# Routing matmuls of full 128 x 128 size, a one-hot table stored tile by tile, and a new order of loads and of the last units

**Profiler page.** The page is one execution under the profiler, slowest core; times in us unless marked ns, Lnnn a source line. Parts: engine busy times, 40 slices in busy tenths (PEclk is TensorE's granted clock), DMA queues, the critical chain, the costliest instruction groups (busy, mean ns, idle before and its releaser), DMA issues.

```text
span 1043.9 us, 15452 instructions
## 1 busy us (share of the span) xinstructions
PE 1000.2 (96%) x6058; PEld 800.1 (77%) x6058; DVE 519.7 (50%) x1084; ACT 295.2 (28%) x525; POOL 216.3 (21%) x189
## 2 busy tenths in 40 slices
PE   5869999999999999999999999999699999999996
PEld 4647777777777777777777777777589989998996
DVE  4445665665656646436546555565253443344320
ACT  3233333333333345201010101010144444444421
POOL 4111211220112100000000000000144355435521
PEclk9989999999999999999999999999899999999999
DMA  9753555565564456946565656563343565456500
GB/s 328 285 193 142 193 208 207 190 213 200 204 222 173 178 186 223 336 162 212 182 222 176 208 185 216 185 213 101 131 136 117 167 199 169 133 171 197 173 35 30
DMA packets 73847, 193.01 MB, mean 185 GB/s; under 512 B 9264, under 2 KB 9520, under 8 KB 73264
## 3 DMA queue, kind: packets, MB, share of 16 engines
q1 hardware_dynamic: 69936, 179.44, 49.8%
q0 software_dynamic: 3840, 12.59, 3.7%
HBM read 129.08 MB, written 62.91 MB: 184 GB/s over the span
## 4 chain that ended last, share of the span: by engine, by line
PE 90%; DMA 5%; DVE 2%; SPq 1%; issue 1%; ACT 0%; POOL 0%; POOLq 0%; DVEq 0%
PE bank L863 26%; PE bank L774 25%; PE bank L897 13%; PE bank L912 13%; DMA staging<-in_w_in 3%; PE bank L743 2%; PE bank L674 2%; PE bank L706 2%; PE bank L801 2%; PE bank L699 1%; PE bank L876 1%; PE bank L826 1%; PE bank L685 1%; SPq L347 1%; DMA kin<-in_k 1%
## 5 line engine op out<-in xcount | busy, mean ns | idle before, releaser
L774 PE MATMUL bank<-x,wi_hi 128*128 128x512 f32 x768 | 247.2, 403 | 4.5 <-ACT u_sb L566 2.5
L774 PEld LDWEIGHTS bank<-x,wi_hi 128*128 128x128 f32 x768 | 139.8, 189 | 56.9 <-ACT u_sb L566 21.6
L522 POOL TENSOR_TENSOR w_lo<-w_raw,w_hi 128x512 fp32r<-128x512 f32 x72 | 93.2, 1303 | 315.2 <-ACT w_hi L624 315.0
L774 PE MATMUL bank<-x,wi_lo 128*128 128x512 f32 x384 | 151.1, 394 | 0.0
L964 DVE SCALAR_TENSOR_TENSOR u_sb<-u_sb,sc_s 128x512 f32<-128x512 f32 x96 | 79.7, 830 | 139.7 <-ACT u_sb L566 139.5
L863 PE MATMUL bank<-wo_b,g_back 128*128 128x512 f32 x576 | 148.7, 405 | 0.0
L624 ACT ACTIVATE w_hi<-w_raw 128x512 fp32r<-128x512 f32 x128 | 76.2, 636 | 164.3 <-DMA w_raw<-in_w 163.9
L863 PEld LDWEIGHTS bank<-wo_b,g_back 128*128 128x128 f32 x576 | 104.8, 190 | 21.6 <-issue 0.8
L566 ACT ACTIVATE u_sb<-bank 128x512 f32<-128x512 f32 x96 | 57.3, 597 | 216.6 <-PE bank L774 209.2
L1199 DVE TENSOR_TENSOR w_lo<-w_raw,w_hi 128x512 fp32r<-128x512 f32 x56 | 60.1, 1073 | 67.1 <-ACT w_hi L624 66.8
L897 PE MATMUL bank<-xg_hi,w_hi 128*128 128x384 f32 x256 | 86.7, 339 | 1.5 <-issue 1.5
(11 more groups left out here) (161 smaller groups left out, 1221.3 us busy)
## 6 DMA issues: line engine op xcount, KB each, us to landing
g_rows<-g_sb SPq DMA_DIRECT2D x96, 512.0 KB, 2.9
g_back<-g_rows SPq DMA_DIRECT2D x96, 512.0 KB, 3.4
w_raw<-in_w SPq DMA_DIRECT2D x128, 256.0 KB, 3.6
x_rows<-x SPq DMA_DIRECT2D x24, 256.0 KB, 4.4
kT<-in_k_turned SPq DMA_DIRECT2D x22, 256.0 KB, 3.5
qT<-in_q_turned SPq DMA_DIRECT2D x22, 256.0 KB, 3.8
kin<-in_k SPq DMA_DIRECT2D x22, 256.0 KB, 4.4
vin<-in_v SPq DMA_DIRECT2D x22, 256.0 KB, 4.6
```

The lines of the kernel that those rows point to most:

```text
L522: pool.tensor_tensor(low, w_raw[:, (p * E_PIECES + n) % RAW, :], high.bitcast(F32), ALU.subtract).then_inc(w1_lo_done, 1)
L774: last = pe.matmul(up[i % 2][:, :], w[:, t, fs], x[:, half, t, :], start=(t == 0 and n_ == 0), stop=(t == DT - 1 and n_ == 2))
```

**Starting point.**

| | before |
|---|---|
| time, median of 3 runs | 1046.79 us (1046.55 to 1047.78) |
| the profiled execution | 1045.84 us |
| its span | 1043.9 us |
| TensorE busy | 1000.2 us, 96% |
| VectorE busy | 519.7 us |
| TensorE busy in 560 to 600, and in 720 to 745 | 40.00 of 40.00 us, 25.00 of 25.00 us |
| TensorE busy in 745 to 760 | 4.56 of 15.00 us, granted clock 0.66 |
| one `spread` on VectorE (128x3072, bfloat16) | 1.76 us |
| the three last scatters on GpSimd start at | 1036.17, 1037.45, 1038.72 us |

**Computes.**

```python
h = x @ w_in                                   # x: 3072 x 512, w_in: 512 x 2048
x = (s * np.maximum(h, 0.0) ** 2 + b) @ w_out  # 2048 x 512

logits = x @ w_gate                            # 3072 x 8
for idx in np.argsort(-logits.flatten()):      # best (token, expert) pair first
    tok, e = idx // 8, idx % 8
    if assigned[tok] < 0 and counts[e] < 384:
        assigned[tok] = e
        counts[e] += 1
for e in range(8):
    mask = assigned == e
    out[mask] = np.maximum(x[mask] @ w1[e], 0.0) @ w2[e]
```

**Modification.** The count matmul always has 2 x 64 columns of weights, the vote matmul always 128 partitions (its weights `unit16` are zero beyond the ways of the pass, and `full16` is zeroed once). The table `here` is stored as tile by position instead of position by tile, it is compared against a 128-element `iota16` that is repeated over the tiles, and it is filled in two halves in two passes. A round takes 53 units instead of 51, and the last three routing steps stand closer together. The SyncE queue waits for the first gather before it loads the weights of the second expert. The last expert does its last six down units in the order of the token tiles.

```diff
-SPAN = [2 ** n for n in BITS]
+SPAN = P // 2
-ROUND_AT, ROUND = 14, 51
-COUNT_AT, VOTE_AT = [0, 6, 14, 21, 26, 32], [3, 10, 17, 23, 28, 34]
-LIST_AT, RANK_AT, OWNED_AT = 35, 38, 43
+ROUND_AT, ROUND = 14, 53
+COUNT_AT, VOTE_AT = [0, 6, 14, 22, 28, 34], [3, 10, 18, 25, 30, 36]
+LIST_AT, RANK_AT, OWNED_AT = 37, 40, 45
...
-ROUTE[_at + RANK_AT + 7] = ("rank", EXPERTS - 1, 0)
-ROUTE[_at + RANK_AT + 13] = ("list", EXPERTS - 2, 0)
+ROUTE[_at + RANK_AT + 5] = ("rank", EXPERTS - 1, 0)
+ROUTE[_at + RANK_AT + 10] = ("list", EXPERTS - 2, 0)
...
+LAST_UNITS = UNITS[:-2 * CT] + [("down", f, t) for t in range(CT) for f in (EF - 2, EF - 1)]
...
-        here, rows16 = put("here", [P, P, TILES], BF16), put("rows16", [P, P, TILES], BF16)
-        over16 = put("over16", [P, TILES * WIDEST], BF16)
+        here, iota16 = put("here", [P, TILES, P], BF16), put("iota16", [P, P], BF16)
+        over16 = put("over16", [P, TILES, SPAN], BF16)
...
+            for j in range(CT):
+                sp.wait_ge(gathered[j], 16)
             for p in range(1, EXPERTS):
                 e = expert_number(p)
...
+            pool.memset(unit16[:, :, :], 0.0).then_inc(units_filled, 1)
+            pool.wait_ge(units_filled, 1)
             for k_ in range(PASSES):
-                pool.memset(unit16[:, k_, :], UNIT[k_]).then_inc(units_filled, 1)
+                pool.memset(unit16[0:WAYS[k_], k_, :], UNIT[k_]).then_inc(units_filled, 1)
...
-                    last = pe.matmul(count_ps[0:2 * wide, :], over16[:, t * wide:(t + 2) * wide],
+                    last = pe.matmul(count_ps, over16[:, t:t + 2, :].rearrange("p t w -> p (t w)"),
                                      chosen16[:, t:t + 2, :].rearrange("p t e -> p (t e)"),
                                      start=(t == 0), stop=(t == TILES - 2))
...
-                pe.matmul(vote_ps, unit16[0:WAYS[k_], k_, :], full16[0:WAYS[k_], :], start=(k_ % HIGH == 0), stop=True,
+                pe.matmul(vote_ps, unit16[:, k_, :], full16[:, :], start=(k_ % HIGH == 0), stop=True,
...
-                    last = pe.matmul(list_ps, here[:, :, t], where16[:, t, :], start=(t == 0), stop=(t == TILES - 1))
+                    last = pe.matmul(list_ps, here[:, t, :], where16[:, t, :], start=(t == 0), stop=(t == TILES - 1))
...
-                for u_, (what, f, t) in enumerate(UNITS):
+                for u_, (what, f, t) in enumerate(UNITS if p + 1 < EXPERTS else LAST_UNITS):
...
-            def spread():
-                dve.wait_ge(rows_filled, 1)
-                dve.tensor_tensor(here[:, :, :], rows16[:, :, :], row[:, :].unsqueeze(1).to_broadcast([P, P, TILES]), ALU.is_equal)
+            def spread(part_):
+                dve.wait_ge(iota_cast, 1)
+                ts = slice(part_ * TILES // 2, (part_ + 1) * TILES // 2)
+                dve.tensor_tensor(here[:, ts, :], iota16[:, :].unsqueeze(1).to_broadcast([P, TILES // 2, P]),
+                                  row[:, ts].unsqueeze(2).to_broadcast([P, TILES // 2, P]), ALU.is_equal)
...
-                        elif k_ == 1:
-                            spread()
-                        elif k_ == 2:
+                        elif k_ in (1, 2):
+                            spread(k_ - 1)
+                        elif k_ == 3:
                             where()
```

More of the change, by code:

```diff
@@ L58 @@
 WAYS = [2 ** n - 1 for n in BITS]
-SPAN = [2 ** n for n in BITS]
+SPAN = P // 2
 WAY_AT = [sum(WAYS[:k]) for k in range(PASSES + 1)]
-MOST, WIDEST = max(WAYS), max(SPAN)
 HIGH_BITS, LOW_BITS = -65536, 65535
-ROUND_AT, ROUND = 14, 51
-COUNT_AT, VOTE_AT = [0, 6, 14, 21, 26, 32], [3, 10, 17, 23, 28, 34]
-LIST_AT, RANK_AT, OWNED_AT = 35, 38, 43
+ROUND_AT, ROUND = 14, 53
+COUNT_AT, VOTE_AT = [0, 6, 14, 22, 28, 34], [3, 10, 18, 25, 30, 36]
+LIST_AT, RANK_AT, OWNED_AT = 37, 40, 45
 ROUTE = {}
@@ L179, in program @@
         x2 = put("x2", [P, OUT_STAGE, DM])
-        unit16 = put("unit16", [MOST, PASSES, P], BF16)
+        unit16 = put("unit16", [P, PASSES, P], BF16)
         dig = put("dig", [P, WAY_AT[PASSES]])
@@ L188, in program @@
         alive, picked = put("alive", [P, EXPERTS]), put("picked", [P, 1])
-        short, full16 = put("short", [WIDEST, EXPERTS]), put("full16", [MOST, EXPERTS], BF16)
+        short, full16 = put("short", [SPAN, EXPERTS]), put("full16", [P, EXPERTS], BF16)
         room, left, owned = put("room", [P, EXPERTS]), put("left", [P, EXPERTS]), put("owned", [P, EXPERTS])
@@ L240, in program @@
         zeroed, ones_filled = sem("zeroed"), sem("ones_filled")
-        consts_cast, rows_filled, units_filled = sem("consts_cast"), sem("rows_filled"), sem("units_filled")
+        consts_cast, iota_cast, units_filled = sem("consts_cast"), sem("iota_cast"), sem("units_filled")
         piece_in = [sem(f"piece_in{i}") for i in range(STAGE)]
@@ L611, in _ @@
             act.wait_ge(g_lo_done, STEPS)
-            act.activation(rows16[:, :, :], cst[:, COLS["iota"]].unsqueeze(2).to_broadcast([P, P, TILES]),
-                           ACT.Copy).then_inc(rows_filled, 1)
+            act.activation(iota16[:, :], cst[:, COLS["iota"]], ACT.Copy).then_inc(iota_cast, 1)
             def x2_copy(tile):
@@ L796, in count @@
             def count(r, k_):
-                wide = SPAN[k_]
                 for t in range(0, TILES, 2):
@@ L807, in vote @@
                 pe.wait_ge(full_ready, r * PASSES + k_ + 1)
-                pe.wait_ge(units_filled, PASSES)
-                pe.matmul(vote_ps, unit16[0:WAYS[k_], k_, :], full16[0:WAYS[k_], :], start=(k_ % HIGH == 0), stop=True,
+                pe.wait_ge(units_filled, PASSES + 1)
+                pe.matmul(vote_ps, unit16[:, k_, :], full16[:, :], start=(k_ % HIGH == 0), stop=True,
                           skip_group_check=True).then_inc(vote_done, 1)
@@ L901, in _ @@
                     else:
-                        if t == 0:
+                        if t == 0 or f >= EF - 2:
                             if p:
@@ L1027, in _ @@
             dve.wait_ge(quad_done, QUADS * N_BLK)
-            dve.memset(over16[:, :], 0.0)
+            dve.memset(over16[:, :, :], 0.0)
+            dve.memset(full16[:, :], 0.0)
             dve.memset(expert_cap[:, :], BIG)
@@ L1040, in over @@
                 n_ = WAYS[k_]
-                reached = over16[:, 0:TILES * SPAN[k_]].rearrange("p (t w) -> p t w", w=SPAN[k_])
                 ways = ways_ps[:, WAY_AT[k_]:WAY_AT[k_ + 1]].unsqueeze(1).to_broadcast([P, TILES // 2, n_])
@@ L1046, in over @@
                     if least is None:
-                        dve.tensor_tensor(reached[:, ts, 0:n_], values, ways, ALU.is_ge).then_inc(over_ready, 1)
+                        dve.tensor_tensor(over16[:, ts, 0:n_], values, ways, ALU.is_ge).then_inc(over_ready, 1)
                     else:
-                        dve.scalar_tensor_tensor(reached[:, ts, 0:n_], values, least[:, 0:1], ways,
+                        dve.scalar_tensor_tensor(over16[:, ts, 0:n_], values, least[:, 0:1], ways,
                                                  ALU.subtract, ALU.is_ge).then_inc(over_ready, 1)
@@ L1076, in counted @@
                 dve.wait_ge(count_done, r * PASSES + k_ + 1)
-                w, odd = WAYS[k_], slice(SPAN[k_], SPAN[k_] + WAYS[k_])
+                w, odd = WAYS[k_], slice(SPAN, SPAN + WAYS[k_])
                 link(dve.tensor_tensor(short[0:w, :], left[odd, :], count_ps[odd, EXPERTS:2 * EXPERTS], ALU.subtract))
@@ L1174, in _ @@
             places()
-            spread()
+            spread(0)
+            spread(1)
             where()
```

**After the run.** New time over old: 0.9765, so faster.

The changed kernel takes 1023.17 us (median of 4 runs, 1019.26 to 1024.03), against 1046.83 us of the kernel before in the same comparison. The ratio is 0.9765, with a 95% interval of 0.9739 to 0.9791: 2.35% faster, 23.7 us by the medians. Timed again in a later comparison it took 1022.02 us.

The account below looks back on a forecast made before the run. TensorE was taken to set the time in the dense layer's down stage. Routing matmuls, gather, last scatter and VectorE's waits gave 1046.8 - 22 - 2 - 1.3 + 0.7 = 1022 us, range 1017 to 1030.

Parts of the forecast that it names:

- Counts with 128 columns in place of 64: Down stage, TensorE: a full count saves about 0.17 + 0.10 us, in 28 counts 7.6 us.
- Votes on 128 partitions in place of 31 or 63: Down stage, TensorE: a vote falls from 0.11 to about 0.04 us, 0.10 less behind it; 42 votes, 7.1 us.
- The list from contiguous weights: Down stage, TensorE: a list's 24 weight loads fall from 1.68 to 0.6 us; seven lists, 7.5 us.
- The second expert's loads behind the first gather: After the down stage: the first gather, 6.81 us while sharing DMA engines with six weight loads, gives an estimated 2 us back.
- The last expert's order: At the end: first tile finished 1.36 us earlier, scatters paced by GpSimd at 1.27 us; last scatter starts about 1.3 us sooner.
- VectorE: One-hot table may lose its two-elements-a-cycle rate; last round's rank waits about 0.1 us, list up to 1.5; 0.7 us charged.
- The final list: Behind the last round: it hides under the wait for stores and gather, so it costs nothing.
- its 22 us: Down stage, TensorE: the gains of counts (7.6 us), votes (7.1 us) and lists (7.5 us) together.

**Why the prediction was right in the sum, and where its terms were off.**

The time is 1023.17 us where 1022 was forecast, inside the range of 1017 to 1030. The main cause is the routing matmuls on TensorE, as forecast: with only the counts and votes made full and the one-hot table stored tile by tile, the kernel took 1023.66 us against 1046.8, 23.1 us less, where the whole change took 1022.02 us in the same comparison, 24.8 less. TensorE has one wait in the down stage of the kernel before, 1.1 us ahead of the first count, and no other, so what these steps lose, the end gains. From the first down matmul to the last the traces show 321.7 us before and 298.6 after.

- Counts with 128 columns in place of 64: forecast 0.27 us each, 7.6 us for 28. With this change alone the kernel took 1039.8 us against 1046.91, 7.1 us, and the trace shows 0.27 us each. The size held. The forecast put 0.10 us of it behind the count; by the starts of the matmuls it is 0.03 behind and 0.08 ahead.
- Votes on 128 partitions in place of 31 or 63: forecast 0.17 us each, 7.1 us for 42. This term was mis-sized. Alone it gave 9.1 us (1037.79 us). The step itself fell from 0.11 to 0.04 us, as forecast. Behind it 0.05 us were gained where 0.10 were forecast, and ahead of it 0.09, which the forecast put at nothing.
- The list from contiguous weights: forecast 7.5 us for seven. Alone it gave 8.0 us (1038.9 us); the trace shows a list falling from 1.70 to 0.62 us between the starts, and 1.12 us per list with what follows it.
- The second expert's loads behind the first gather: forecast 2 us. The gathers did speed up (the one in the chain took 6.81 us before and 3.68 after), and the first expert matmul comes 12.7 instead of 14.9 us behind the last down matmul. What the forecast left out is TensorE's clock in the first expert matmuls, below. With the loads let go early again the whole change takes 1021.99 us, against 1023.17 and 1022.02 with the wait: a gain that the times don't show, and 1.6 us in the traces, up to the end of the first 36 expert matmuls.
- The last expert's order: forecast 1.3 us. From TensorE's last matmul to the end it is 6.6 us instead of 7.8, so 1.2, by the traces; it is 7.8 in every kernel with the old order and 6.6 in every one with the new. It wasn't run alone.
- VectorE: the table did lose half its rate (1.76 us for half of it, as long as for all of it before). Within the rounds nothing waits. In the last round the list waits 1.3 us and the rank about 0.1 us. The forecast named both waits, up to 1.5 and 0.1 us, but charged 0.7 us; 1.4 was due. The final list waits 4.1 us for its table and costs nothing, as forecast: the first gather starts 3.7 us behind the last down matmul in both kernels.

What this leaves of the parts beside the three matmuls is small: a last scatter 1.2 us earlier, about 1.6 us at the gather, and 1.4 us of waits against them. The two medians on one chip differ by 1.6 us, inside their intervals. That the forecast came within 1.2 us is partly luck: the routing matmuls gave more than its 22 us (24.2 by the three kernels with one part each), the waits cost twice what it charged, and its 2 us at the gather aren't there between the traces of the kernel before and after.

The missing term is the clock. Three stretches of the kernel before (columns: stretch, its length, busy us of TensorE, weight loads, VectorE, ScalarE and GpSimd, granted clock, DMA share, GB/s), then four of the kernel after:

```profile
749.00:755.00 6.00, 0.00 (x0) 0.00 (x0) 0.00 (x0) 0.00 (x0) 2.58 (x3) 0.50 0.91 301
755.00:758.00 3.00, 2.52 (x12) 2.39 (x12) 0.69 (x1) 1.14 (x2) 0.00 (x0) 0.50 0.20 80
759.00:762.00 3.00, 2.27 (x13) 2.30 (x14) 0.63 (x1) 0.00 (x0) 2.34 (x3) 1.00 0.33 89
```

```profile
729.00:731.00 2.00, 0.00 (x0) 0.00 (x0) 0.13 (x1) 0.00 (x0) 1.70 (x2) 0.50 0.72 160
731.00:735.00 4.00, 3.28 (x12) 2.15 (x12) 1.38 (x2) 1.19 (x2) 0.14 (x1) 0.50 0.38 117
735.00:741.00 6.00, 4.54 (x15) 4.53 (x15) 0.69 (x1) 0.82 (x2) 2.84 (x3) 0.50 0.81 254
742.00:745.00 3.00, 3.00 (x19) 3.00 (x18) 1.99 (x3) 1.84 (x4) 1.69 (x2) 1.00 0.51 195
```

TensorE stands idle behind the down stage in both, and the clock falls to 0.50 (1.2 GHz). In the kernel after it has fallen by 729, behind the 4.1 us wait for the final list's table and before a gather has landed. Before, it was back at 1.00 (2.4 GHz) at 759, before the first expert matmul at 759.73, and the first 36 took 6.50 us. After, it stayed at 0.50 until about 741.8, while the first expert matmuls had started at 736.50, and the 36 took 8.91 us. These 2.4 us pay back the 2.2 us that the gather gained between these two traces. The 36 matmuls took 8.02, 8.17, 8.06 and 8.85 us in the kernels with counts, votes, list and all three alone, which have the old loads; so the 6.50 of the kernel before is the odd one, and why the clock came back so early there stays open. Beside kernels whose clock also came back late, the wait of the loads gains the 1.6 us.

**What to carry to other kernels.**

Small matmuls put between large ones should have the full 128 x 128 shape with contiguous weights, even if half of it is padding: here that was worth 23 us in 1047 with the same number of matmuls, in a stage where TensorE is never short of work. Price such a step by the distance between the starts on both sides of it, since its own row hides most of the cost. An idle gap of TensorE that gets shorter gives back less than it shrinks by, when the matmuls behind it run at the low clock: add up to the end of the first group behind the gap, not to its start. Here, with the loads behind the gather, the first expert matmul came 2.5 us sooner and the end of the first 36 only 1.6.

**What the runs showed of the hardware.**

TensorE's weight loads in the kernel before, by line and shape (busy us, mean ns of one, idle before):

```profile
L826 PEld LDWEIGHTS bank<-where,here 128*128 128x128 bf16 x192 | 14.0, 175 | 2.2 <-issue 2.2
L801 PEld LDWEIGHTS bank<-chosen,over 128*64 128x64 bf16 x276 | 10.4, 112 | 8.2 <-issue 8.2
L801 PEld LDWEIGHTS bank<-chosen,over 128*128 128x128 bf16 x144 | 4.4, 96 | 3.2 <-issue 3.2
```

- A matmul of a count took 0.039 us with 64 weight columns (0.47 us for 12) and 0.025 us with 128 (0.30). A weight load took 112 ns with 64 columns and 96 ns with 128: the smaller one is the slower. The Trainium skill, page "TensorE: Matmul & The Clock Gate", section "Weight-path perf modes — Fast Weight Load (FWL) and DoubleRow", says that the fast load is on when there are 128 weight columns and the type isn't FP32; the trace agrees, by those two numbers.
- The list's weight loads took 175 ns with 24 elements (48 bytes) between columns and 96 ns with none. The Trainium skill, page "Advanced Engine Details and Errata", section "SBUF Cachelines", says that an access pays a penalty when each one falls in a new 16-byte line, as it does at that stride; the trace agrees, by 175 against 96 ns (96 is also what the list's own loads take in the kernel after).
- A vote on 31 partitions in place of 128 costs about 0.09 us ahead of it and 0.12 us from its start on, one on 63 partitions 0.09 and 0.10, while its own row is 0.17 against 0.18 us. The runs show the cost; what TensorE does in it they don't show.
